# Attention with two feed-forward blocks: the values of two pairs issued in six visits instead of nine

**Profile.** How to read it: one execution, slowest core, us unless ns; L and a number is a source line. 1 busy time by engine, 2 the same in 40 slices (tenths; PEclk the granted TensorE clock), 3 DMA queues, 4 the chain that set the end, 5 groups by cost and what they waited for, 6 DMA issues and landing times.

```text
span 1187.0 us, 18509 instructions
## 1 busy us (share of the span) xinstructions
PE 1139.0 (96%) x6648; PEld 1034.7 (87%) x6648; DVE 703.3 (59%) x1471; ACT 559.3 (47%) x1083; POOL 299.7 (25%) x346
## 2 busy tenths in 40 slices
PE   4799999999899999999999998999999999999998
PEld 3677777776699999999999998999999999999997
DVE  5888888888599788878787896322121121211211
ACT  4788888888655444444454555322121121211211
POOL 4888888887200000000000033710000000000000
PEclk9999999999999999999999999999999999999999
DMA  5333432321422000000000022410000000000000
GB/s 141 81 83 72 103 94 72 93 63 65 136 68 65 11 1 1 0 0 0 0 0 0 10 63 62 117 36 27 1 19 8 0 27 0 0 26 0 27 1 27
DMA packets 32044, 47.45 MB, mean 40 GB/s; under 512 B 5872, under 2 KB 15088, under 8 KB 31984
## 3 DMA queue, kind: packets, MB, share of 16 engines
q1 hardware_dynamic: 31504, 46.09, 14.4%
q10 hardware_dynamic: 480, 0.59, 0.2%
HBM read 41.94 MB, written 4.72 MB: 39 GB/s over the span
## 4 chain that ended last, share of the span: by engine, by line
PE 79%; DVE 9%; POOL 5%; issue 4%; ACT 2%; DMA 0%; SPq 0%; DVEq 0%; POOLq 0%; ACTq 0%
PE YB L334 5%; PE YB L336 5%; PE YB L335 5%; PE HB L336 5%; PE HB L334 5%; PE HB L335 5%; PE AB L334 4%; PE OB L402 4%; PE OB L401 4%; PE BB L336 4%; PE AB L335 4%; PE AB L336 4%; PE BB L335 4%; PE BB L334 4%; PE OB L400 4%
## 5 line engine op out<-in xcount | busy, mean ns | idle before, releaser
L886 DVE TENSOR_TENSOR bc<-AB,bc 128x384 f32<-128x384 f32 x72 | 40.1, 557 | 264.7 <-ACT bc L692 264.7
L915 POOL TENSOR_TENSOR W<-stage,W 128x512 fp32r<-128x512 f32 x39 | 54.5, 1417 | 426.6 <-ACT W L482 426.6
L692 ACT ACTIVATE bc<-BB 128x384 f32<-128x384 f32 x72 | 35.3, 490 | 262.9 <-PE BB L336 259.9
L334 PE MATMUL YB<-g_hi,W 128*128 128x384 f32 x384 | 131.8, 343 | 8.2 <-DVE g_lo L806 6.0
L335 PE MATMUL YB<-g_lo,W 128*128 128x384 f32 x384 | 131.1, 342 | 0.0
L336 PE MATMUL YB<-g_hi,W 128*128 128x384 f32 x384 | 131.0, 341 | 0.0
L334 PE MATMUL HB<-x_hi,W 128*128 128x384 f32 x384 | 129.8, 338 | 0.0
L335 PE MATMUL HB<-x_lo,W 128*128 128x384 f32 x384 | 129.5, 337 | 0.0
L336 PE MATMUL HB<-x_hi,W 128*128 128x384 f32 x384 | 129.5, 337 | 0.0
L726 DVE TENSOR_REDUCE nmax<-S 128x1 f32<-128x576 f32 x144 | 108.5, 753 | 32.3 <-PE S L232 17.4
L494 ACT ACTIVATE e_sb<-S,nmax 128x576 f32<-128x576 f32 x144 | 105.2, 741 | 22.3 <-DVE nmax L726 18.9
(11 more groups left out here) (86 smaller groups left out, 2652.8 us busy)
## 6 DMA issues: line engine op xcount, KB each, us to landing
stage<-w SPq DMA_DIRECT2D x68, 256.0 KB, 2.7
qk_raw<-qkT SPq DMA_DIRECT2D x32, 288.0 KB, 3.9
v_sb<-v SPq DMA_DIRECT2D x16, 320.0 KB, 2.9
out<-xT SPq DMA_DIRECT2D x18, 256.0 KB, 2.6
qk_raw<-qkT SPq DMA_DIRECT2D x30, 144.0 KB, 3.4
qk_raw<-qkT SPq DMA_DIRECT2D x30, 128.0 KB, 3.8
qk_raw<-qkT SPq DMA_DIRECT2D x30, 16.0 KB, 3.5
qk_raw<-qkT ACTq DMA_DIRECT2D x2, 144.0 KB, 5.6
```

The costliest lines, as they stand in the source:

```text
L334: pe.matmul(o, w_hi, m_hi, start=first, stop=False)
L915: pool.tensor_tensor(w_slot(at, 1), stage[stage_of[q]][:], w_slot(at, 0).bitcast(f32), ALU.subtract).then_inc(s_wlo, 1)
```

**Timings so far.**

| what | before |
|---|---|
| median of three runs | 1187.82 us (1186.82 to 1187.87) |
| the profiled execution's own time | 1189.23 us |
| its span in the profile | 1187.0 us |
| TensorE matmul busy over the span | 1139.0 us (96%) |
| VectorE busy over the span | 703.3 us (59%) |
| ScalarE busy over the span | 559.3 us (47%) |
| GpSimd busy over the span | 299.7 us (25%) |

**Reference program.**

```python
def _attn_ref(q, k, v, tau):          # each (4, 8, 576, 64) float32
    scores = 1.0 / np.sqrt(64) * np.matmul(q, k.transpose(0, 1, 3, 2))
    thresh = np.max(scores, axis=-1, keepdims=True) - tau
    scores = np.where(scores >= thresh, scores, -1000000000.0)
    attn = np.exp(scores - np.max(scores, axis=-1, keepdims=True))
    attn = attn / (np.sum(attn, axis=-1, keepdims=True) + 1e-09)
    return np.matmul(attn, v)

def reference(...):
    x = attention, laid out as (2304 tokens, 512)
    h = x @ w_in                       # 512 -> 2048
    x = (h * np.tanh(softplus(h))) @ w_out
    return ((x @ w_a) * (x @ w_b)) @ w_out2    # 512 -> 1536 -> 512
```

**Change tried.** The order in which two engines issue the attention's work is changed; no instruction is added or taken away. On TensorE, the ten `values` pieces of a body stood in nine visits (eight single pieces and one visit of two); they now stand in six: pieces 0 and 1, 2 and 3, then 4, for each of the two pairs. Some transposes move with them. On ScalarE, `evacuate`, `split_hi` and `x_out` move between the exponentials to follow.

```diff
--- before.py
+++ after.py
@@ -277,46 +277,46 @@
                 score(m, 0)
                 transpose(m - 2, 9)
                 score(m, 1)
+                transpose(m - 2, 10)
+                transpose(m - 1, 0)
+                score(m, 2)
+                transpose(m - 1, 1)
+                score(m, 3)
                 values(m - 2, 0)
-                transpose(m - 2, 10)
-                score(m, 2)
-                transpose(m - 1, 0)
-                score(m, 3)
                 values(m - 2, 1)
-                transpose(m - 1, 1)
+                score(m, 4)
                 transpose(m - 1, 2)
-                score(m, 4)
+                score(m, 5)
                 transpose(m - 1, 3)
-                score(m, 5)
+                transpose(m - 1, 4)
+                transpose(m - 1, 5)
+                score(m, 6)
+                transpose(m - 1, 6)
+                score(m, 7)
                 values(m - 2, 2)
-                transpose(m - 1, 4)
-                score(m, 6)
-                transpose(m - 1, 5)
-                score(m, 7)
                 values(m - 2, 3)
-                values(m - 2, 4)
-                transpose(m - 1, 6)
                 score(m, 8)
                 transpose(m - 1, 7)
                 score(m + 1, 0)
-                values(m - 1, 0)
+                values(m - 2, 4)
                 transpose(m - 1, 8)
                 transpose(m - 1, 9)
                 score(m + 1, 1)
                 transpose(m - 1, 10)
                 score(m + 1, 2)
+                values(m - 1, 0)
                 values(m - 1, 1)
                 transpose(m, 0)
                 score(m + 1, 3)
                 transpose(m, 1)
                 score(m + 1, 4)
+                transpose(m, 2)
+                transpose(m, 3)
+                score(m + 1, 5)
+                transpose(m, 4)
+                score(m + 1, 6)
                 values(m - 1, 2)
-                transpose(m, 2)
-                score(m + 1, 5)
-                transpose(m, 3)
-                score(m + 1, 6)
                 values(m - 1, 3)
-                transpose(m, 4)
                 transpose(m, 5)
                 score(m + 1, 7)
                 transpose(m, 6)
@@ -550,24 +550,24 @@
                 split_hi(m + 1, 0, 0)
                 split_hi(m + 1, 1, 0)
                 evacuate(m - 1, 0)
+                evacuate(m - 1, 1)
                 exp_tile(m, 2)
                 exp_tile(m, 3)
-                evacuate(m - 1, 1)
                 evacuate(m - 1, 2)
-                evacuate(m - 1, 3)
                 exp_tile(m, 4)
                 exp_tile(m, 5)
+                evacuate(m - 1, 3)
                 evacuate(m - 1, 4)
+                evacuate(m - 1, 5)
+                evacuate(m - 1, 6)
+                exp_tile(m, 6)
+                exp_tile(m, 7)
                 split_hi(m + 1, 0, 1)
                 split_hi(m + 1, 1, 1)
-                evacuate(m - 1, 5)
-                exp_tile(m, 6)
-                exp_tile(m, 7)
-                evacuate(m - 1, 6)
-                x_out(m - 2)
                 evacuate(m - 1, 7)
                 exp_tile(m, 8)
                 exp_tile(m + 1, 0)
+                x_out(m - 2)
                 evacuate(m - 1, 8)
                 evacuate(m - 1, 9)
                 if m == PAIRS - 2:
@@ -575,9 +575,9 @@
                 evacuate(m - 1, 10)
                 exp_tile(m + 1, 1)
                 exp_tile(m + 1, 2)
-                evacuate(m, 0)
                 split_hi(m + 2, 0, 0)
                 split_hi(m + 2, 1, 0)
+                evacuate(m, 0)
                 if m == PAIRS - 2:
                     weight_hi(0)
                     weight_hi(1)
@@ -585,15 +585,15 @@
                 exp_tile(m + 1, 3)
                 exp_tile(m + 1, 4)
                 evacuate(m, 2)
-                split_hi(m + 2, 0, 1)
-                split_hi(m + 2, 1, 1)
+                evacuate(m, 3)
                 if m == PAIRS - 2:
                     weight_hi(2)
                     weight_hi(3)
-                evacuate(m, 3)
+                evacuate(m, 4)
                 exp_tile(m + 1, 5)
                 exp_tile(m + 1, 6)
-                evacuate(m, 4)
+                split_hi(m + 2, 0, 1)
+                split_hi(m + 2, 1, 1)
                 evacuate(m, 5)
                 evacuate(m, 6)
                 exp_tile(m + 1, 7)
```

**Predicted.** TensorE was not taken as the only bound: scores also wait for masks, at VectorE's unchanged pace of about 3.6 to 3.9 us per two tiles. Net loss about 0.6 us a body, 4 us over seven and a half: 1191.5 us, range 1182 to 1199.

**Effect.** The kernel needs nearly the same time, 0.33% more.

The kernel takes 1191.61 us (median of 18 runs) against 1187.26 us (18 runs of the kernel before beside them): ratio 1.0033, 95% interval 1.0024 to 1.0042. It is slower by about a third of a per cent.

The account below looks back on a forecast made before the run.

Parts of the forecast that it names:

- The main cause of the slower time: Attention steps: those without values wait for the mask, two-piece steps become TensorE's own; about 1.4 us a body lost.
- The cost of a visit: TensorE: 0.15 us inside a visit plus about 0.1 us for entering; three visits of 0.25 us saved, 0.75 us a body.
- The wait of a first piece: TensorE: the 0.31 us wait of the pair's first piece for a copy should go too.
- The new wait of transpose 5: Ahead of score 6, needs copy 3, made after both exponentials; score starts near 236.3 instead of 235.87, 0.4 us later.
- The forecast of up to 4.2 us for a step with two pieces: Attention body: a step with two pieces and its transposes becomes TensorE's own, by an estimate up to 4.2 us.
- 1.06 us gained: TensorE, per body: 0.75 us from three visits saved, and the 0.31 us wait of the first piece gone.
- 1.4 us lost to the spreading: Attention body: steps without values wait for the mask, two-piece steps fill TensorE; about 1.4 us a body lost.
- The strongest way to the other side: Mask waits are slack the freed TensorE time takes up: 1.06 us a body, 8 us off, 1180 us; faster: chance 0.28.

**Why the prediction was right.**

The prediction was 1191.5 us, slower, and 1191.61 us was measured. A body issues the attention work of two pairs; it has nine steps, each from one score tile to the second next, since VectorE takes the tiles in twos. A visit is a stretch of TensorE's order in which one or two pieces of `values` stand together.

- **The main cause of the slower time** was forecast: merged pieces make some steps TensorE's own, while the steps they were taken from hardly get shorter, because the chain from score over maximum, exponential and mask sets their length. The step between scores 1 and 3 of the second pair of a body, which got two pieces, went from 3.57 to 4.38 us, where a body as a whole went from 35.06 to 35.92 us, 0.86 us longer. Of the 4.38 us, 4.18 us are TensorE's own time: with a lighter VectorE (row_max reads half of each tile) that step has no wait left and takes so long. The steps left without values went from 3.90 to 3.77, from 4.22 to 4.21 and from 4.30 to 4.61 us; with the lighter VectorE the first two took 3.50 and 3.91 us, so it is the chain that holds them. With one piece put back from the long step as a visit of its own, and ScalarE's splitting for GpSimd moved earlier, that step fell to 3.76 us, the body to 35.33 us, and the kernel took 1187.90 us, ratio 1.0016 (1.0004 to 1.0029) to the kernel before.
- **The cost of a visit** was sized at 0.25 us, three visits a body. Two pieces together took 2.10 us and a single one 1.13 us, so the part inside the visit, 0.15 us by the rows of before and 0.16 us here, held. The 0.1 us for entering had no row in the prediction; the trace of before bears it out: from a score's last matmul to a piece it is 0.22 us, to a transpose 0.13 us. The time was freed, and waited away: TensorE's listed waits between 50 and 295 us rose from 8.0 to 22.7 us. The trace had said so before. The Trainium skill, in "Perfetto Trace Analysis", section "Identifying the Most-Contended Engine", says that a busy matmul row doesn't show how near TensorE is to its limit, and that weight-load busy time and the share of peak arithmetic should be taken instead. This case fits that: in 35 us of the kernel before, matmuls were busy for 33.69 us but weight loads for 24.94 us, less than VectorE's 30.79 us.
- **The wait of a first piece** for a copy, 0.31 us once a body, was expected to go. It did: the step that held it fell from 4.02 to 3.66 us.
- **The new wait of transpose 5**, which now stands ahead of score 6 and needs a copy that ScalarE makes behind two exponentials, was forecast at 0.4 us a body. The step grew by 0.31 us. That this is a loss of its own was wrong: with the transpose moved behind score 6, the step was 0.29 us shorter and the next one 0.21 us longer, a body 35.83 us, and the time, 1190.63 us, can't be told from the changed kernel's.
- **Missed:** ScalarE now splits the next pair's second head later. GpSimd waits 2.17 us for it, its denominators come late, and VectorE waits 0.64 us in the very step that is too long for TensorE. With this alone mended a body was 35.89 us (0.03 us less) and the kernel took 1191.33 us; with one piece moved back alone it was 35.62 us (0.30 us less) and 1190.46 us; both gave 0.59 us. Missed as well: transpose 10, between the two scores of that step, needs a copy that now stands behind `x_out` on ScalarE. It starts 0.76 us behind the first score instead of 0.61 us, which is most of the 0.2 us from 4.18 to 4.38 us. The forecast of up to 4.2 us for a step with two pieces, given without its working, was right on TensorE's own 4.18 us.
- **The size** fits partly by luck. The forecast's terms, 1.06 us gained, 1.4 us lost to the spreading and 0.4 us lost to the new wait, add up to a loss of 0.74 us a body, not 0.6 us, and 0.6 us over seven and a half bodies is 4.5 us, not 4; the 1.4 us had no working either. Measured, the steps that shrank gave 0.75 us, the three that grew with two pieces took 1.30 us and the step of transpose 5 took 0.31 us: 0.86 us a body. But the last body lost only 0.34 us, and in the profiled execution the first one started 0.70 us earlier, mostly by a short early stretch at TensorE's faster pace.
- **The strongest way to the other side**, waits for masks that the freed time would take up (1180 us), failed because the mask chain's own length is behind those waits. With row_max reading half of each tile, which shortens that chain, a body with six visits fell from 35.92 to 34.90 us and one with nine from 35.06 to 34.66 us. Six visits then took 1182.13 us and nine 1181.86 us, which can't be told apart; the body with six stayed 0.24 us longer, so merging brought no gain there either.

What stays open is the rest of 0.27 us a body in the kernel with both edits. Against the kernel before, the steps from scores 2 and 4 of the first pair are still 0.29 and 0.30 us longer (3.98 and 4.60 us), those from scores 1 and 5 of the second 0.19 and 0.15 us, and the others 0.66 us shorter in all. In the first of them ScalarE's second pair of exponentials comes after two copies, and VectorE waits 0.19 us for it; the second is the step of transpose 5; in the third the late transpose 10 puts the second score off by 0.19 us; the fourth ends without a wait, on its two pieces. Putting the copies and `x_out` back was not tried, and no run has the old order of TensorE with the new one of ScalarE, so these shares are read from the traces and not shown by a run.

**What to carry to other kernels.**

In a loop through several engines, merging visits of one engine saves time only in the steps that it ends itself; lay out the steps of the tightest loop, write each engine's own time into each, and move work only into steps with room. Where the steps each have a floor of their own, as here, an even spread of the work can be worth more than a few tenths of a microsecond of switching. Where two waits end close together, mending one shows little: before a cause is dropped, try it together with the other one.

**What the runs showed of the hardware.**

A visit of TensorE to another kind of matmul group had a price: about 0.15 us inside the visit (a single group of eight matmuls 1.13 us, two groups together 2.10 us) and 0.09 us on the way in (0.22 us from a score's last matmul to a piece, 0.13 us to a transpose).

At the start of the stage the matmuls of 288 columns started 0.24 us apart in all eight profiled executions, and later 0.13 us apart; in the kernel before the change comes near 38.6 us. Its granted clock reads 1.00 from 8 to 52 us all the same, so that row doesn't show the slower pace. In the changed kernel's execution the pace was 0.13 us for a short while, from 22.7 to 24.0 us, and 0.24 us again from 26.3 us to 37.9 us; there the granted clock read 1.00 from 20 to 24 us, in which TensorE was busy for 2.11 of 4.00 us, then 0.54 from 24 to 28 us and 0.50 from 28 to 36 us, the lower of its two levels (1.2 GHz). The short while at the faster pace is most of why the first full body started at 47.63 us against 48.33 us: from one pair of score tiles to the next it was 3.54 us (22.72 to 26.26), against 4.12 us before (22.83 to 26.95). From the first score tile to that body it was 38.73 us here and 39.33 us before, but 39.36 to 39.63 us in the four runs that changed only the order of the changed kernel further, so the early start is luck of one execution and not the new order's doing.
